# Attention start-up: where in the load queue the keys for the second four items' norms stand

**Profiler page.** One profiled execution on the slowest core, in us unless ns is written; L12 is line 12 of the kernel. 1 busy time (PEld: TensorE's weight loads), 2 busy tenths in 40 slices (PEclk: granted clock), 3 DMA queues, 4 the chain that ended last, 5 costly groups with the idle time before them and its releaser, 6 DMA issues. The chain is left out here.

```text
span 1019.5 us, 27418 instructions
## 1 busy us (share of the span) xinstructions
PE 890.6 (87%) x11523; PEld 606.5 (59%) x11523; DVE 565.2 (55%) x998; ACT 561.2 (55%) x1045; POOL 238.9 (23%) x291
## 2 busy tenths in 40 slices
PE   1799989999978404999999999999999999999995
PEld 1688878888865203676666676555555555555553
DVE  5577787877744734655565532544444444444442
ACT  2577777777755234666666643545454454544542
POOL 3466766765641172000000000001001010010101
PEclk9999999999997757999999999999999999999998
DMA  7043434333100177454444400000000000000000
GB/s 276 18 131 110 129 115 127 101 105 118 43 3 2 40 256 286 142 156 149 144 153 143 150 1 2 1 1 32 1 1 32 1 31 0 5 25 0 32 1 31
DMA packets 38109, 78.81 MB, mean 77 GB/s; under 512 B 3816, under 2 KB 26480, under 8 KB 38000
## 3 DMA queue, kind: packets, MB, share of 16 engines
q1 hardware_dynamic: 34928, 67.77, 21.1%
q0 software_dynamic: 3072, 9.45, 2.5%
HBM read 67.76 MB, written 9.45 MB: 76 GB/s over the span
## 5 line engine op out<-in xcount | busy, mean ns | idle before, releaser
L1403 PE MATMUL bankH<-rows_or_y,wd 128*128 128x512 f16 (+1 forms) x864 | 201.8, 379 | 1.7 <-PEq L1042 1.7
L1415 PE MATMUL bankO<-wd,gd_hi 128*128 128x384 f16 x768 | 187.4, 326 | 0.6
L1403 PEld LDWEIGHTS bankH<-rows_or_y,wd 128*128 128x128 f16 x864 | 84.5, 98 | 93.6 <-issue 1.8
L1415 PE MATMUL bankO<-wd,gd_lo 128*128 128x384 f16 x384 | 125.2, 326 | 0.0
L650 DVE CAST_PREDICATED merge<-pair_mask,bankA 128x512 f16<-128x512 uint16 x120 | 85.4, 712 | 59.7 <-PE bankA L374 59.3
L1415 PEld LDWEIGHTS bankO<-wd,gd_hi 128*128 128x128 f16 x768 | 74.6, 98 | 62.1 <-DVE gd_lo L1477 2.8
L1500 POOL DMA_INDIRECT out<-o_rows,dest x24 | 25.1, 1046 | 347.2 <-ACT o_rows L1454 235.3
L1470 DVE SCALAR_TENSOR_TENSOR gd<-hd_exp,hd 128x512 f32<-128x512 f32 x96 | 66.4, 692 | 66.8 <-ACT hd_exp L1440 66.8
L1477 DVE SCALAR_TENSOR_TENSOR gd_lo<-gd,gd_hi 128x512 f16<-128x512 f32 x96 | 66.4, 692 | 64.5 <-ACT gd_hi L1448 64.5
L1448 ACT ACTIVATE gd_hi<-gd 128x512 f16<-128x512 f32 x96 | 60.5, 630 | 69.0 <-DVE gd L1470 68.2
L1438 ACT ACTIVATE hd<-bankH 128x512 f32<-128x512 f32 x96 | 57.2, 596 | 71.9 <-PE bankH L1403 71.7
(11 more groups left out here) (199 smaller groups left out, 1633.5 us busy)
## 6 DMA issues: line engine op xcount, KB each, us to landing
kq_t<-in_kq_rows SPq DMA_DIRECT2D x24, 512.0 KB, 4.3
stage<-in_moe_w SPq DMA_DIRECT2D x24, 512.0 KB
stage<-in_moe_w SPq DMA_DIRECT2D x32, 384.0 KB
k_tok<-in_k_pad SPq DMA_DIRECT2D x24, 384.0 KB, 3.1
rows_or_y<-x_sorted SPq DMA_DIRECT2D x12, 385.0 KB, 7.8
k_norm<-in_k_tok SPq DMA_DIRECT2D x24, 192.0 KB, 3.6
v_in<-in_v_tok SPq DMA_DIRECT2D x24, 192.0 KB, 2.4
stage<-in_moe_w_in SPq DMA_DIRECT2D x8, 384.0 KB
```

The source lines that it names most:

```text
L1403: last = nc.tensor.matmul(h_bank[f % 4][:, :], wd1[:, a, c, P * f:P * f + P], y_t[:, b, c, bass.ds(blk * NB, NB)], start=c == a == b == 0, ...
L1415: last = nc.tensor.matmul(o_bank[s][:, 0:DM], (g_lo if a else g_hi)[:, f % 4, P * s:P * s + P], wd2[:, b, f, :], start=f == a == b == 0, s ...
```

**Old kernel.**

| what | value |
|---|---|
| median of 3 runs | 1025.73 us (1023.41 to 1025.89) |
| the profiled execution: time, span | 1021.24 us, 1019.5 us |
| TensorE busy in the span | 890.6 us (87%) |
| VectorE, ScalarE, GpSimd busy | 565.2, 561.2, 238.9 us |
| TensorE busy, slices 1 to 4 of 40 (25.5 us each) | 1, 7, 9, 9 tenths |
| moved in slices 1 and 2 | 276 GB/s, 18 GB/s |
| mean granted TensorE clock | 0.964 |

**Task.**

```python
B, H, S, D = 4, 8, 768, 48
k_n = k / (np.linalg.norm(k, axis=-1, keepdims=True) + 1e-06)
state = np.zeros((B, H, D, D))
for t in range(S):
    kt, vt, bt = k_n[:, :, t], v[:, :, t], beta[:, :, t, None]
    y[:, :, t] = np.einsum('bhd,bhde->bhe', q[:, :, t], state)
    v_old = np.einsum('bhde,bhd->bhe', state, kt)
    state = state + bt[..., None] * np.einsum('bhd,bhe->bhde', kt, vt - v_old)
x = y.transpose(0, 2, 1, 3).reshape(B * S, H * D)    # 3072 tokens of 384
# then, per token: x = gate * relu(x @ w1[e]) @ w2[e], e the best expert
# then: elu(x @ w_in) @ w_out
```

**Modification.** The loads of `k_norm` for items 4 to 7 are issued by SyncE in the start-up, behind the rows of products of items 0 and 1, each after the square of the item that held its buffer. Rows of products, values and padded keys of the first items follow. The loop issues `k_norm` from item 8 on, where it issued it from item 4 on.

```diff
                 load_norm_keys(Item(0, n))
             sp.dma_start(beta_t[:], beta_in).then_inc(s_beta, 16)
             load_kq(Item(0, 0))
+            load_kq(Item(0, 1))
+            for n in range(B, 2 * B):
+                sp.wait_ge(s_ksq, n - B + 1)
+                load_norm_keys(Item(0, n))
             for n in range(B):
-                load_kq(Item(0, n + 1))
+                if n + 2 < KQ:
+                    load_kq(Item(0, n + 2))
                 load_v(Item(0, n))
                 load_keys(Item(0, n))
@@
                     sp.wait_ge(s_dsp, it.n + 1)
                     load_keys(nxt)
-                if B <= keys.n < NT:
+                if 2 * B <= keys.n < NT:
                     sp.wait_ge(s_ksq, keys.n - B + 1)
                     load_norm_keys(keys)
```

**Outcome.** Run time went down by 0.7%.

| what | before | after |
|---|---|---|
| median of 16 runs of each | 1023.76 us (1019.43 to 1027.58) | 1016.54 us (1011.79 to 1020.43) |
| ratio, 95% interval | | 0.993 (0.9912 to 0.9947) |
| profiled execution: time, span | 1021.24 us, 1019.5 us | 1017.75 us, 1016.0 us |
| mean granted TensorE clock | 0.964 | 0.954 |

The kernel is faster by 7.2 us in the medians (1023.76 less 1016.54), and by 5.4 to 9.0 us if the interval is applied to 1023.76.

The account below looks back on a forecast made before the run. One load, item 4's keys that GpSimd's first square waits for, was taken to bound the kernel where the change acts. 1025.7 less 7.5 at the pipeline's head gave 1018.2 us; predicted 1018.3 us, range 1014.5 to 1021.7.

Parts of the forecast that it names:

- The load is the bound, and it will land well before 12 us: At GpSimd's first square: it waits 13.74 us for item 4's keys, until 20.38; moved, they land well before 12 us.
- VectorE's constants and one sum of squares then bind, first masked product at 14.7: Head of the pipeline, VectorE: constants until 14.12, sum of squares 0.55, first masked product about 14.7 instead of 22.24.
- What is pushed back lands in time: Rows, values and padded keys from item 2 on: moved back some 2.5 us by 0.77 MB, no wait expected.
- The shift reaches the end whole: After the head of the pipeline: later loads follow the pipeline, so the 7.5 us should reach the end whole.

**Why the prediction was right.**

The main cause of the 7.2 us is GpSimd's wait for late keys in front of the attention's pipeline. Before the change GpSimd stood 13.74 us, until 20.38, for the keys of item 4, whose load had been issued behind all the start-up's other loads, at 11.31. The change issues it and its three fellows from 4.09, and the first masked product starts at 15.20 us instead of 22.24. With the same four loads left out, in the old order, the ratio of the times to the kernel before was 0.9927 (0.9899 to 0.9955), the change's own 0.993: taking that wait away, with nothing moved, gives a gain of the same size.

The forecast was 1018.3 us and the time 1016.54, but the sum had two errors of opposite sign. It took 7.5 us from 1025.7, a median of three runs of the kernel before. Sixteen runs gave 1023.76, so its start was 1.9 us too high, and the gain was 7.2 us and not 7.5.

**The load is the bound, and it will land well before 12 us.** Right: 10.96. That the place in the queue decides it was shown by a middle place, behind item 2's transfers, which gave 17.73. By the Trainium skill's page "DMA: Bandwidth & Descriptors", section "Queues, rings and completion order", each DMA engine takes the descriptors of one issuing engine's queue in order; these traces agree: the keys came at 10.96, 17.73 and 20.38 us with 1.0, 3.9 and 5.0 MB ahead of them, besides 0.9 MB of the first keys and `beta`. From place to place that makes, by estimate, 416 to 420 GB/s (2.82 MB in 6.77 us, 1.11 MB in 2.65). The prediction priced the queue at 316 GB/s, the mean of a window that also holds the start before anything moves; at the later rate the 0.77 MB pushed ahead of others cost 1.9 us and not 2.5.

**VectorE's constants and one sum of squares then bind, first masked product at 14.7.** The order was right, the size off by 0.5 us: it started at 15.20, and 7.04 us were won there instead of 7.5. The prediction took VectorE's durations from a trace in which GpSimd stood idle beside them. With the change GpSimd works at the same time, and the two get in each other's way. One product of two small tiles took 0.55 us instead of 0.19, from 11.29 to 11.84, just past the end of GpSimd's square at 11.79, and five casts took 0.81 instead of 0.60 beside GpSimd's mask. These two delays, 0.36 and 0.21 us, account for the 0.5. With the square held back until the rates were made, the product took 0.19 again. The Trainium skill's page "SBUF — State Buffer", section "SBUF: two separate sides", says that a VectorE instruction in a two-port mode, or with two SBUF inputs beside a GpSimd instruction that reads SBUF, and the GpSimd instruction lock a shared pair of ports against each other for a whole instruction. By that rule the product waits for the square's end, and the traces agree: it ended 0.05 us behind the square here, and 0.04 and 0.05 in the kernels with item 4's keys alone early and with four spare loads.

**What is pushed back lands in time.** Right. Between 16 and 60 us no engine waited for a transfer, neither with the change nor with four further loads of 192 KB in front of what is pushed back, where the ratio was 0.9926. The margin given for it, 4 us of pipeline for each item, holds only from the first masked product to the second (15.20 and 19.01 us); from item 0's stored rows on an item took 10 us and more, which leaves the loads more time.

**The shift reaches the end whole.** The medians agree, 7.2 us against 7.04 at the start, but their interval is 5.4 to 9.0, so that the two lie 0.2 us apart is partly luck, and no trace shows the shift carried through. The lead over the one trace of the kernel before was 7.04 us at the first masked product, 9.5 at the stored rows of item 0 and 3.4 at those of item 23. Part of the loss was a pause of TensorE of 2.03 us with no wait in the program, with some 3.4 us at 1.2 GHz behind it. Three more kernels that started early (the four loads left out; four spare loads; the square held back) led by 7.8 to 8.1 us at item 0 and by 2.5 to 4.1 at item 23. All are compared with one trace of the kernel before, whose execution, 1021.24 us, was 2.5 us faster than that kernel's median. Whether it was a lucky one, or an early start costs something later, stays open.

**All four loads, or the first?** The prediction moved them together and didn't ask. With item 4's alone moved, the ratio was only 0.9984, since GpSimd waited for item 5's until 20.73. So the second load is needed as well as the first. That items 6 and 7 need theirs follows from the program, where each body squares the keys of its own item; no run moved two or three alone.

**What to carry to other kernels.**

Look at what the first step of each engine's loop waits for, and at how many bytes stand ahead of that load; a small load for a later item can hold up the first one when the engine runs its steps in a fixed order. Move all loads that the first bodies need, not only the one in the longest wait: the next stands right behind it. Before you add durations from an engine that worked alone, ask which engine will now work beside it.

**What the runs showed of the hardware.**

GpSimd and VectorE slow each other in some short instructions: two copies of VectorE took 1.38 us beside a square of GpSimd, 0.76 without, and the square 1.05 us instead of 0.83; five casts took 1.53 us beside a square and a mask, 0.81 beside the end of a mask, 0.60 beside nothing. Not in all: VectorE's five short sums took 0.72 us beside the mask (13.14 to 13.86 us after the change) and without it. Holding the first square back gave 0.36 us at one place and took 0.72 at the next (1.53 less 0.81). And executions of one kernel on one core spread over 8.6 us here, 0.85% of the time, more than the gain of 7.2 us, so a single pair of executions can show half of it (3.5 us here) and only the medians of many can be trusted with it.
